# Expert routing with other places for the search digits, the first transposes and the identity products

### What is the reference?

```python
logits = x @ w_gate                       # 2304 x 8
for idx in argsort(-logits.flatten()):    # greedy, best first
    tok, e = idx // E, idx % E
    if assigned[tok] >= 0 or counts[e] >= cap: continue    # cap = 288
    assigned[tok] = e; counts[e] += 1
for e in range(8):
    mask = assigned == e
    out[mask] = maximum(x[mask] @ w1[e], 0) @ w2[e]         # 512 -> 1024 -> 512
```

### What does the change do?

It moves the places of the digits, of the rank and of the transposes in the rounds; splits the lists of digits by where each list wraps into the next round; puts `act_yo` behind all four `act_x`; puts seven identity products (`pe_warm`) ahead of the first list and drops the five between the two early digits of the second search; and turns the first rows in three parts between those digits, with VectorE's `dve_x` ahead of the second `dve_digit`.

```diff
-        COUNT = [49, 55, 60, 3, 10, 18]
-        SUM = [51, 57, 62, 5, 12, 19]
-        COUNT_FIRST = [0, 0, 1, 6, 12, 19]
-        SUM_FIRST = [0, 0, 2, 7, 14, 20]
-        RANK, LIST = 28, 40
-        TURN_X = [59, 59, 62, 62]
-        TURN_Y = [49, 55, 60]
+        COUNT = [49, 58, 63, 5, 13, 21]
+        SUM = [54, 60, 1, 7, 15, 23]
+        COUNT_FIRST = [0, 0, 3, 8, 14, 21]
+        SUM_FIRST = [0, 0, 5, 10, 16, 23]
+        RANK, LIST = 29, 40
+        TURN_X = [60, 60, 62, 62]
+        TURN_Y = [49, 58, 63]
         TURN_LAST = 3
 
         def digits_at(s, r, steps, first_steps, first, following, second):
+            split = next(i for i in range(DIG) if steps[i] < steps[0])
             for i in range(DIG):
                 if first and i >= EARLY_DIGITS and s == first_steps[i]:
                     yield r + 1, i
-                if s == steps[i] and (second if i < SPLIT else following and not first):
-                    yield r + 2 if i < SPLIT else r + 1, i
+                if s == steps[i] and (second if i < split else following and not first):
+                    yield r + 2 if i < split else r + 1, i
...
-        def pe_first_x(pe):
-            for c in range(GT):
-                pe.wait_ge(first_gathered[c], 16)
-                for kk in range(KC):
-                    x = pe.transpose(FIRST_X[kk][:, c * GP:(c + 1) * GP], xg[:, c, kk * 128:(kk + 1) * 128], ident[0:GP, 0:GP])
-                    if c == GT - 1:
-                        x.then_inc(x_turned, 1)
+        def pe_first_x(pe, c):
+            pe.wait_ge(first_gathered[c], 16)
+            for kk in range(KC):
+                x = pe.transpose(FIRST_X[kk][:, c * GP:(c + 1) * GP], xg[:, c, kk * 128:(kk + 1) * 128], ident[0:GP, 0:GP])
+                if c == GT - 1:
+                    x.then_inc(x_turned, 1)
...
                         act_x(act, r + 1, 0)
                         act_x(act, r + 1, 1)
-                        act_yo(act, r, d)
                         act_x(act, r + 1, 2)
                         act_x(act, r + 1, 3)
+                        act_yo(act, r, d)
...
             def _(dve):            # the second search; the first is unchanged
+                dve_best(dve, 1)
+                dve_hot(dve, 1)
+                dve_key_digits(dve, 1)
+                dve_full(dve, 1, 0)
+                dve_digit(dve, 1, 0)
+                dve_full(dve, 1, 1)
                 for kk in range(KC):
                     dve_x(dve, 0, kk, FIRST_X)
+                dve_digit(dve, 1, 1)
                 dve_round(dve, 0, first=True)
...
             def _(pe):
-                for m, digits in ((0, DIG), (1, EARLY_DIGITS)):
-                    for i in range(digits):
-                        pe_count(pe, m, i)
-                        pe_sum(pe, m, i)
-                        if m == 1 and i < digits - 1:
-                            pe_warm(pe, WARM_OVER)
-                    if m == 0:
-                        pe_rank(pe, m)
-                        pe_list(pe, m)
-                        pe_warm(pe, WARM_NEXT)
-                pe_first_x(pe)
+                for i in range(DIG):
+                    pe_count(pe, 0, i)
+                    pe_sum(pe, 0, i)
+                pe_rank(pe, 0)
+                pe_warm(pe, WARM_LIST)
+                pe_list(pe, 0)
+                pe_warm(pe, WARM_NEXT)
+                pe_count(pe, 1, 0)
+                pe_sum(pe, 1, 0)
+                pe_first_x(pe, 0)
+                pe_first_x(pe, 1)
+                pe_count(pe, 1, 1)
+                pe_first_x(pe, 2)
+                pe_sum(pe, 1, 1)
                 pe_round(pe, 0, first=True)
...
-WARM_NEXT, WARM_OVER = 9, 5
-SPLIT = 3
+WARM_LIST, WARM_NEXT = 7, 9
```

More of the change, by code:

```diff
@@ L1490, in _ @@
             def _(dve):
-                for m, digits in ((0, DIG), (1, EARLY_DIGITS)):
-                    dve_best(dve, m)
-                    if m == 0:
-                        dve.wait_ge(init, CLEARED)
-                    dve_hot(dve, m)
-                    dve_key_digits(dve, m)
-                    for i in range(digits):
[L1498 to L1505, removed]
+                dve_best(dve, 0)
+                dve.wait_ge(init, CLEARED)
+                dve_hot(dve, 0)
+                dve_key_digits(dve, 0)
+                for i in range(DIG):
+                    dve_full(dve, 0, i)
+                    dve_digit(dve, 0, i)
+                dve_choose(dve, 0)
+                dve_ahead(dve, 0)
+                dve_places(dve, 0)
+                dve_first_list(dve)
+                dve_rows(dve, 0)
+                dve_best(dve, 1)
[4 more added lines that the diff above has]
+                dve_full(dve, 1, 1)
                 for kk in range(KC):
                     dve_x(dve, 0, kk, FIRST_X)
+                dve_digit(dve, 1, 1)
                 dve_round(dve, 0, first=True)
```

### Where does the old version spend its time?

How to read it: one execution, slowest core, us unless ns; L and a number is a source line. 1 busy time by engine, 2 the same in 40 slices (tenths; PEclk the granted TensorE clock), 3 DMA queues, 4 the chain that set the end, 5 groups by cost and what they waited for, 6 DMA issues and landing times. The chain is left out here.

```text
span 919.7 us, 21176 instructions
## 1 busy us (share of the span) xinstructions
PE 836.9 (91%) x7632; PEld 757.9 (82%) x7632; DVE 526.1 (57%) x1424; ACT 404.8 (44%) x1000; POOL 316.5 (34%) x327
## 2 busy tenths in 40 slices
PE   5888999999999999999999999459889998999995
PEld 4777888889888898888989898359888888888895
DVE  4877766656765566564444444566465675666520
ACT  2565554444543544444444444023435444354451
POOL 4551122202221222030000000055767667676781
PEclk9999999999999999999999999659999999999998
DMA  7976421321332213101001000053461552624610
GB/s 152 238 196 162 132 64 44 89 77 25 76 88 66 72 39 88 51 24 48 13 12 35 0 24 1 24 192 119 135 210 28 207 169 90 208 62 172 211 51 26
DMA packets 100389, 85.49 MB, mean 93 GB/s; under 512 B 64752, under 2 KB 72944, under 8 KB 100336
## 3 DMA queue, kind: packets, MB, share of 16 engines
q1 hardware_dynamic: 97264, 75.34, 28.4%
q0 software_dynamic: 3072, 9.44, 3.6%
HBM read 70.60 MB, written 14.16 MB: 92 GB/s over the span
## 5 line engine op out<-in xcount | busy, mean ns | idle before, releaser
L495 PE MATMUL PS<-xs,W 128*128 128x256 f32 x1728 | 238.4, 288 | 1.5 <-DVE xT L405 1.3
L495 PEld LDWEIGHTS PS<-xs,W 128*128 128x128 f32 x1728 | 226.7, 193 | 12.8 <-issue 3.5
L495 PE MATMUL PS<-W,g 128*128 128x512 f32 x864 | 223.7, 396 | 4.0 <-DVE g L627 3.4
L495 PEld LDWEIGHTS PS<-W,g 128*128 128x128 f32 x864 | 152.6, 188 | 35.3 <-DVE g L627 8.2
L591 ACT ACTIVATE scratch<-PS,minus 128x256 f32<-128x256 f32 x144 | 68.4, 475 | 222.2 <-DVE scratch L618 222.1
L618 DVE TENSOR_SCALAR scratch<-PS 128x256 f32<-128x256 f32 x144 | 60.9, 423 | 117.6 <-PE PS L495 117.3
L414 POOL TENSOR_TENSOR P<-P,top 128x640 f32<-128x640 f32 x16 | 22.0, 1376 | 264.3 <-DVE top L372 264.3
L1402 POOL TENSOR_TENSOR w1s<-w1r,w1s 128x512 fp32r<-128x512 f32 x64 | 80.8, 1282 | 38.1 <-ACT w1s L1308 37.9
L1418 POOL TENSOR_TENSOR w2s<-w2r,w2s 128x512 fp32r<-128x512 f32 x64 | 81.3, 1286 | 25.0 <-ACT w2s L1332 24.8
L1225 PE MATMUL PS<-exs,w1s 128*128 128x288 f32 x256 | 83.5, 326 | 4.2 <-DVE ehs L1361 3.6
L1225 PE MATMUL PS<-ehs,w2s 128*128 128x288 f32 x256 | 81.2, 317 | 1.1 <-POOL w2s L1418 1.1
(11 more groups left out here) (182 smaller groups left out, 1406.4 us busy)
## 6 DMA issues: line engine op xcount, KB each, us to landing
w1r<-in_moe_w SPq DMA_DIRECT2D x16, 1024.0 KB, 5.1
w2r<-in_moe_w SPq DMA_DIRECT2D x16, 1024.0 KB
vd<-in_v SPq DMA_DIRECT2D x16, 288.0 KB
xt<-xT SPq DMA_DIRECT2D x16, 288.0 KB, 2.2
y<-scratch SPq DMA_DIRECT2D x18, 256.0 KB, 2.2
vw<-in_v SPq DMA_DIRECT2D x68, 64.0 KB, 2.5
scratch<-in_moe_w_in SPq DMA_DIRECT2D x8, 512.0 KB, 5.4
scratch<-in_moe_w_out SPq DMA_DIRECT2D x8, 512.0 KB, 5.1
```

What stands on the lines that cost most here:

```text
L495: r = pe.matmul(psum, wsel(w[i]), xsel(x[j]), start=first and t == 0, stop=last and t == 2)
```

### What were the times without the change?

| what | value |
|---|---|
| median of 3 runs | 920.7 us |
| the profiled execution | 921.39 us, span 919.7 us |
| busy share: TensorE / VectorE / ScalarE / GpSimd | 91 / 57 / 44 / 34 % |
| mean granted TensorE clock | 0.959 of full |
| granted clock 580-600, 600-620, 620-640 us | 0.52, 0.50, 0.87 |

### Faster or slower?

Run time went down by 0.55%.

With the change the kernel took 916.61 us in the median of 28 runs (913.3 to 920.88), beside 921.88 us for the kernel before on the same chip: ratio 0.9945, 95% interval 0.993 to 0.9959. That is 5.3 us less, where 10 were forecast. The time differs between chips, so each ratio here is taken on one chip.

A forecast was written before the change was run, and what follows sets the result against it. TensorE was taken to bound the expert rounds, idling where sums wait for `full`. 920.7 us - 11 (waits removed) + 3 (transposes' give-back) - 2 (start) = 910.7 us, range 904 to 917.

The forecast's parts named there:

- Bound and place: Expert rounds: TensorE bounds them, idle mainly where first and fifth digits' sums wait for `full`; 11 of 13.7 us go.
- the give-back: First rows' transposes, right behind a sum: the second pair waits about 0.5 us for PSUM banks, six rounds, 3 us.
- No net cost that I can see: Last sum of the search, six steps ahead of the rank instead of nine: no net cost seen.
- The second failed step: Waits for `full` from 640 to 900 us: 13.7 us in 12 places, two per search, 11 expected to go.
- The stage ahead of round 0: Transition before round 0: transposes replace ten identity products (2.46 us); start gains 1 to 2.5 us, round 0 at low clock.
- The identity products ahead of the list: Products put before the first list: said to fill idle time.
- The way to the other side: Rounds: later choice delays weights, GpSimd's first subtraction, gather and transposes by 1.5 us or more each; about 922 us; slower 0.06.

### Why the change brought half of the forecast on one chip and nothing on another

**The main cause.** On the first chip the change took away what it was made for: of the 13.7 us that TensorE waited in six rounds for `full`, the flag of the search that VectorE makes, 13.3 us went. But it put 10.3 us of other waits in their place, where 3 had been allowed for, and the rounds went from 225.26 to 220.25 us. The whole kernel went from 921.9 to 916.6 us; 910.7 had been forecast. On another chip the same old kernel waited only 7.3 us at these sums, so there was less to take, while about as much came back: its rounds took 218.4 us, the changed kernel's 220.0, and the whole change measured 1.0004 (0.9983 to 1.0026).

**Bound and place: right.** It was said that TensorE bounds the rounds and stands idle where two sums of the search, of the first and the fifth digit, wait for flags while GpSimd issues its gathers and scatters. The change puts these sums behind the issues, and the waits all but vanished, from 13.7 to 0.4 us; 11 had been forecast to go. Waits of the counts for VectorE's masks fell as well, from 4.0 to 1.0 us, which nobody had named.

**The failed step on the first chip: the give-back, sized at 3 us, was 10.3.** Only the transposes of the next rows were priced, at 0.5 us in each of six rounds; their waits were 1.7 us. Overlooked was VectorE's order: the sums moved behind steps 7 and 15, where a tile of the first layer also ends. VectorE then makes the next mask (1.36 us) ahead of that tile's residue, the subtraction that TensorE needs at steps 12 and 20. The waits for residues rose from 2.9 to 7.4 us. With these two sums put one step earlier they fell to 2.5 us, and the rounds from 220.4 to 218.0 us. "No net cost that I can see" was said of the last sum, which came to stand six steps ahead of the rank in place of nine: rank and list waited 3.7 us. With the last sum one step earlier too, the rounds took 216.1 us, and the whole kernel, with the new stage ahead of round 0, 0.9952 (0.9927 to 0.9976) of the old one, on the chip where the changed rounds alone gave 1.0012 (0.9984 to 1.004). Not in the sum either: TensorE's own work in the six rounds, 205.4 us against 202.4 in old rounds at the same clock, and a last stretch that is 0.9 us longer. More waits went than forecast and more came back, so that the time still lay inside the stated 904 to 917 us is in part luck.

**The second failed step: a price read from one trace was taken for the price.** The 13.7 us were counted as if each execution paid them. The flag is released at one of three times, about 0.6 us ahead of the end of GpSimd's last issue, 0.1 us behind it or 0.8 to 0.95 us behind it, and TensorE then idles 0.2 to 0.4, 0.8 to 1.1 or 1.5 to 1.8 us. Three more traces of the old kernel on one chip waited 13.0 to 15.7 us, one on another chip 7.3, and the old rounds behind the new stage on a third 10.0. On the first chip the price held; elsewhere it did not. A clue stood in the forecast's own trace: its 12 waits ranged from 0.28 to 1.79 us, though only two steps of the stream were concerned.

**The stage ahead of round 0: right.** A gain of 1 to 2.5 us was forecast. From the first count to the list in round 0 it took 54.35 us, and with this stage alone changed 54.56; six traces of the old stage show 55.92 to 57.03. The timing of the kernel with this stage alone, 1.001 (0.9992 to 1.0028) of the old one, does not show the gain. Its trace has the latest first count of all, 589.33 us against 584.8 to 588.6, in work that the change leaves alone; the old kernel was not traced on that chip, so why the gain is missing stays open. The identity products ahead of the list filled idle time, and the clock rose to the high level for 3.4 us behind them, but it had fallen again when round 0 began.

**The clock: missed, and on the good side.** The forecast gave it no price in the rounds. In the first trace of the old kernel two rounds at 0.96 took 38.3 to 38.7 us, the other four 36.8 to 37.3. In the traces of old rounds there are nine such falls, and each began within 0.6 us of the end of a wait of 1.5 to 1.8 us. Between the same lists the new rounds have no wait over 1.02 us and no fall in five traces, two of them with sums moved earlier. The Trainium skill, page "TensorE: Matmul & The Clock Gate", section "What's actually happening", has the clock gate follow how busy the engine has been recently. The traces agree in that these falls stand at idle time; but a long wait alone does not decide it, for only three of the five waits of 1.55 us and more in one trace brought a fall.

**The way to the other side: its mechanism was there, its size was not.** It was feared that the later choice would delay the weights and the gather by 1.5 us a round. The loads of w1 did start later, 5.2 in place of 6.6 us ahead of the last list. The wait for the gather was 0.4 us in six rounds, and 2.08 in place of 1.47 us in the last, whose stretch grew by 0.9 us. With the last sum, and so the choice, one step earlier that last wait was 1.30 us.

**Open.** What fixes the release of the flag; that late flags in the scatters belong to some chips rests on six traces of the old rounds, four with them and two without, and chip and session are not separated. Also open is why TensorE is busy 2.9 us longer in the new rounds.

### What carries over to other kernels?

A wait that ends with another engine's issue window has a spread: read each of its occurrences, not only the total, and price its removal from the lowest to the highest. When a piece of work is moved in a stream, list what else the other engine does at the new step and in which order; one mask of 1.36 us ahead of a residue gave back here 4.5 us in six rounds, a third of what the removed waits had brought. Take a gain of half a per cent on a second chip before you count on it.

### What did the runs show of the hardware?

While GpSimd issues its indirect transfers (three of 0.92 to 0.95 us, 0.30 us apart), instructions of VectorE and ScalarE that wait for TensorE started late. A count takes 0.6 us by the profile. Where it came 2 us or more behind the last issue of a gather, `full` started 0.63 to 0.65 us after the count's start; where it began during the issues, 1.5 to 3.3 us after it. ScalarE idled 3.4 to 4.0 us ahead of its copy of `yo`. In the old rounds the starts of `full` stand at three times against the end of the last issue (about -0.6, +0.1 and +0.8 to +0.95 us); in the scatters the last occurs in four traces and not in the two from other chips.

The Trainium skill, page "SBUF — State Buffer", section "SBUF: two separate sides", lets only the port pair shared by VectorE and GpSimd contend among the engines. ScalarE was held here as well, to 0.9 us behind the last issue (760.00 against 759.07), and masks and residues of VectorE ran inside a scatter's issues (662.57 to 664.69 us), so that pair alone doesn't explain these waits. No run here shows what does.
